# State carried every 64 positions instead of every 128 in a fused linear-attention and two-MLP kernel

### Which function is being tuned?

```python
for t in range(S):
    state = alpha[:, :, t, :, None] * state + np.einsum('bhd,bhe->bhde', k[:, :, t], v[:, :, t])
    y[:, :, t] = np.einsum('bhd,bhde->bhe', q[:, :, t], state)
...
h = x @ w_in                                      # 384 -> 2048
x = (np.maximum(h, 0.0) + alpha * np.minimum(h, 0.0)) @ w_out   # 2048 -> 384
...
out = ((x @ w1) * (x @ w2)) @ w3 @ w_out          # 384 -> 1024 -> 1024 -> 384
```

### Which lines change?

A chunk of 128 positions is split into two halves of 64, and the state is carried over each half: four steps in a unit (decay, then add K times V of the half), two VectorE instructions each. The seventh level, with its copied tile of scores, is gone, and a unit has seven visits. K is transposed for both chunks in every unit; K times V comes in two sets, in visits 0 and 1 of the next unit, and Q times the state in four. Scores go through three tiles instead of two. The visits are laid at every second place, 17 of them stand before the first tile. W_in is split in 8 pieces instead of 6, at earlier visits; W_out is split in the first tile alone. The last product of the kernel takes the high parts first. The order of the loads follows.

```diff
 ROWS = LANE + HD
-LEVELS = 7
-MASKED = LEVELS - 1
+SUBS = CHUNKS * 2
+LEVELS = 6
 VISITS = LEVELS + 1
+SCORES = 3
...
-STAGE = 1024
+STAGE = 768
...
@@ -40,11 +41,11 @@
 X3 = 16
 LINE = 512
 
-EARLY = 2 * VISITS + 2
-W3_AT = [0, 0, 0, 2] + [4, 4, 4, 3] * 3 + [3, 3]
-W_IN_AT = {8: 0, 10: 1, 12: 2, 14: 3, 16: 4, 17: 5}
-SLOTS = [0, 1, 3, 5, 7, 9, 10, 12, 14, 16, 18, 19, 21, 23, 25, 26]
-SPLIT_AT = (8, 14)
+EARLY = 2 * VISITS + 3
+W3_AT = [0, 0, 0, 2] + [4] * 13
+W_IN_AT = {6: 0, 7: 1, 8: 2, 10: 3, 11: 4, 12: 5, 13: 6, 14: 7}
+SLOTS = list(range(0, 4 * VISITS, 2))
+SPLIT_AT = (9, 14)
 X2_AT = (5, 6, 7)
 FIN = F2 - 1 + DK
 KV = SLOT
...
 def state_steps(u):
-    return sum(4 if carries(n) else 2 for n in range(u))
+    return sum(2 * SUBS if carries(n) else 2 * SUBS - 2 for n in range(u))
 
...
+    masks_sb, _ = at("masks_sb", [P, LEVELS, HALF], U8)
+    chunk_prod = [at(f"chunk_products{r}", [P, PAIRS // 2, CHUNKS, 2, 2])[0] for r in range(2)]
...
     vs, _ = at("v_rows_sb", [P, 2, BLOCKS, HD])
-    scores = [at(f"scores{r}", [P, 2, BLOCKS // 2, HALF])[0] for r in range(2)]
-    last, _ = at("last_scores_or_k_rows", [P, BLOCKS * ROWS])
-    last_scores = last[:, 0:2 * SLOT].rearrange("p (h c s) -> p h c s", h=2, c=BLOCKS // 2)
-    ktr = last[:, :].rearrange("p (c a r) -> p c a r", c=CHUNKS, a=PAIRS)
+    scores = [at(f"scores{r}", [P, 2, BLOCKS // 2, HALF])[0] for r in range(SCORES)]
+    ktr, _ = at("k_rows", [P, CHUNKS, PAIRS, ROWS])
     state_in = [at(f"state_in{r}", [P, PAIRS, HD])[0] for r in range(2)]
-    state_mid, _ = at("state_mid", [P, PAIRS, HD])
+    state_mid = [at(f"state_mid{c}", [P, PAIRS, HD])[0] for c in range(1, SUBS)]
     base[0] = (base[0] + LINE - 1) // LINE * LINE
     y3, _ = at("y_last_pair", [P, SPAN])
...
         def score_tile(l):
-            return scores[l % 2][:, :, :, :] if l < MASKED else last_scores
+            return scores[l % SCORES][:, :, :, :]
+
+        def state_before(u, c):
+            if c == SUBS:
+                return state_in[(u + 1) % 2]
+            return state_mid[c - 1] if c else state_in[u % 2]
 
...
             load_q(1)
-            load_w3(2)
-            load_v_low(1)
             load_w_in(0)
             load_w_in(1)
+            load_v_low(1)
             load_w3(3)
+            load_v_high(1)
             store_wp(0)
-            load_v_high(1)
+            load_w_in(2)
+            load_kb(2)
+            load_w_in(3)
             load_w3(4)
-            load_w_in(2)
...
+                if l == 2 and u:
                     pe.wait_ge(s_st, state_steps(u))
                 if u >= 2:
-                    pe.wait_ge(s_mask, MASKED * u + l)
+                    pe.wait_ge(s_mask, LEVELS * u + l)
                 elif l >= 2:
-                    pe.wait_ge(s_mask, MASKED * u + l - 1)
+                    pe.wait_ge(s_mask, LEVELS * u + l - 1)
...
-            if l < MASKED:
-                pe.wait_ge(s_mask, MASKED * u + l + 1)
-            else:
-                pe.wait_ge(s_scopy, u + 1)
+            pe.wait_ge(s_mask, LEVELS * u + l + 1)
             for c2 in range(BLOCKS // 2):
                 for n in range(2):
                     for par in range(2):
@@ -553,20 +558,27 @@
             pe.wait_ge(s_kr, LEVELS * (u + 1))
             if u == 0:
                 pe.wait_ge(s_const, 32)
-            for c in range(CHUNKS if carries(u) else 1):
+            for c in range(CHUNKS):
                 for a in range(PAIRS):
-                    mm = pe.transpose(sc[:, c, ROWS * a:ROWS * (a + 1)], kw[1][0:ROWS, cols(block_of(a, c))],
+                    mm = pe.transpose(sc[:, c, ROWS * a:ROWS * (a + 1)], kw[LEVELS % 2][0:ROWS, cols(block_of(a, c))],
                                       ident[0:ROWS, 0:ROWS])
                 mm.then_inc(s_tr, 1)
 
-        def k_v_product(pe, u):
-            pe.wait_ge(s_vrow, 16 * (u + 1))
-            for c in range(CHUNKS if carries(u) else 1):
-                pe.wait_ge(s_kt, transposed(u) + c + 1)
-                for a in range(PAIRS):
-                    for h in range(2):
-                        mm = pe.matmul(sc[lane(h), c, KV + HD * a:KV + HD * (a + 1)], ktr[:, c, a, lane(h)],
-                                       vs[:, h, block_of(a, c), :], start=True, stop=True)
+        def k_v_product(pe, u, c):
+            if c == 0:
+                pe.wait_ge(s_vrow, 16 * (u + 1))
+                pe.wait_ge(s_kt, 2 * u + 2)
+            else:
+                pe.wait_ge(s_st, state_steps(u) + 4)
+                if u + 1 < UNITS:
+                    pe.wait_ge(s_mask, LEVELS * (u + 1) + 1)
+            for a in range(PAIRS):
+                for n in range(2):
+                    for part in range(2 if c == 0 or carries(u) else 1):
+                        h = part ^ n
+                        steps = slice(HALF * part, HALF * (part + 1))
+                        mm = pe.matmul(sc[lane(h), part, KV + HD * a:KV + HD * (a + 1)], ktr[steps, c, a, lane(h)],
+                                       vs[steps, h, block_of(a, c), :], start=True, stop=True)
             mm.then_inc(s_ktv, 1)
 
...
                 pe.wait_ge(s_qu, LEVELS * (u + 1))
                 if third(u) == 0:
                     pe.wait_ge(s_si, u // THIRDS + 1)
+                else:
+                    pe.wait_ge(s_st, state_steps(u))
             else:
-                pe.wait_ge(s_st, state_steps(u) + 2)
-            held = state_mid if c else state_in[u % 2]
+                pe.wait_ge(s_st, state_steps(u) + 2 * c)
+            held = state_before(u, c)
+            half = slice(HALF * (c % 2), HALF * (c % 2 + 1))
             for a2 in range(PAIRS // 2):
                 for n in range(2):
                     for par in range(2):
                         h = par ^ n
-                        mm = pe.matmul(y_bank[par][lane(h ^ par), cols(2 * a2 + c)], held[lane(h), 2 * a2 + par, :],
-                                       qb[u % 2][lane(h), cols(block_of(2 * a2 + par, c))],
+                        mm = pe.matmul(y_bank[par][lane(h ^ par), cols(2 * a2 + c // 2)][:, half],
+                                       held[lane(h), 2 * a2 + par, :],
+                                       qb[u % 2][lane(h), cols(block_of(2 * a2 + par, c // 2))][:, half],
                                        start=False, stop=True, skip_group_check=True)
-            if c == 1:
+            if c == SUBS - 1:
                 mm.then_inc(s_qs, 1)
 
         def attention_pe(pe, u, k):
-            if k == 0 and u:
-                k_v_product(pe, u - 1)
-            if k == 1 and u:
-                q_state(pe, u - 1, 1)
+            if k < 2 and u:
+                k_v_product(pe, u - 1, k)
+            if k == 2 and u:
+                q_state(pe, u - 1, 3)
             if k < LEVELS and u < UNITS:
                 score_product(pe, u, k)
             if k == 0 and u:
                 q_state(pe, u - 1, 0)
-            if k == 2:
+            if k == 1 and u:
+                q_state(pe, u - 1, 1)
+                q_state(pe, u - 1, 2)
+            if k == 3:
                 scores_v(pe, u, 0)
-            if k >= 2:
-                scores_v(pe, u, k - 1)
-            if k == LEVELS:
+                scores_v(pe, u, 1)
+            if k == 4:
+                scores_v(pe, u, 2)
+            if k == 5:
+                scores_v(pe, u, 3)
+                scores_v(pe, u, 4)
+            if k == 6:
+                scores_v(pe, u, 5)
                 k_transposes(pe, u)
 
...
+            def last_out_block(f):
+                hi, lo = [w[:, f, :] for w in (wo_hi, wo_lo)]
+                x_h, x_l = ab_hi[f % 2][:, :], ab_lo[f % 2][:, :]
+                part = [slice(P * m, P * (m + 1)) for m in range(DK)]
+                for m in range(DK - 1):
+                    pe.matmul(acc_bank[m], hi[:, part[m]], x_h, start=False, stop=False)
+                    pe.matmul(acc_bank[m], lo[:, part[m]], x_h, start=False, stop=False)
+                pe.wait_ge(s_ablo, TILES * F2)
+                for m in range(DK - 1):
+                    pe.matmul(acc_bank[m], hi[:, part[m]], x_l, start=False, stop=True).then_inc(s_fin, 1)
+                three_passes(pe, acc_bank[DK - 1], [hi[:, part[DK - 1]], lo[:, part[DK - 1]]], [x_h, x_l], False, True)\
+                    .then_inc(s_fin, 1)
+
             def out_block(i, f):
                 n = F2 * i + f
                 if i == 0:
                     pe.wait_ge(s_wplo, f + 1)
                 pe.wait_ge(s_abhi, n + 1)
+                if n == TILES * F2 - 1:
+                    last_out_block(f)
+                    return
                 pe.wait_ge(s_ablo, n + 1)
                 for m in range(DK):
                     if f == 0:
...
-        def chunk_decay(u, c):
-            return chunk_prod[u % 2][0:ROWS, c, :].unsqueeze(2).to_broadcast([ROWS, PAIRS, HD])
+        def decayed_state(dve, u, c):
+
```

(154 more changed lines are left out.)

14 lines of the change are left out of this document (3 added, 11 removed).

### What did one profiled run look like?

The page is one execution under the profiler, slowest core; times in us unless marked ns, Lnnn a source line. Parts: engine busy times, 40 slices in busy tenths (PEclk is TensorE's granted clock), DMA queues, the critical chain, the costliest instruction groups (busy, mean ns, idle before and its releaser), DMA issues.

```text
span 899.6 us, 21517 instructions
## 1 busy us (share of the span) xinstructions
PE 876.4 (97%) x9312; PEld 697.9 (78%) x9312; DVE 408.6 (45%) x546; ACT 264.4 (29%) x461; POOL 300.3 (33%) x296
## 2 busy tenths in 40 slices
PE   3999999999999999999999999999999999999998
PEld 3665777877777877777778778887888888888886
DVE  3355666565566556565555535533222222223121
ACT  2334333323322333223223224222232222222212
POOL 5443565556554655465546323320000000000000
PEclk9999999999999999999999999999999999999999
DMA  9686233323122322232221014210100102020000
GB/s 312 205 270 222 93 118 94 114 96 112 58 70 93 116 63 65 93 111 64 64 93 51 2 40 125 86 45 27 36 35 2 70 1 70 1 71 1 36 0 36
DMA packets 26223, 73.30 MB, mean 81 GB/s; under 512 B 3937, under 2 KB 7713, under 8 KB 24897
## 3 DMA queue, kind: packets, MB, share of 16 engines
q1 hardware_dynamic: 26128, 71.92, 25.0%
HBM read 59.72 MB, written 11.01 MB: 79 GB/s over the span
## 4 chain that ended last, share of the span: by engine, by line
PE 92%; DVE 3%; issue 2%; DMA 1%; SPq 1%; ACT 1%; DVEq 0%; ACTq 0%
PE bank L265 15%; PE bank L266 14%; PE bank L267 14%; PE more_score_banks L265 8%; PE more_score_banks L266 7%; PE more_score_banks L267 7%; PE score_banks L524 5%; PE bank L546 4%; PE bank L616 4%; PE score_banks L267 4%; PE score_banks L265 4%; PE score_banks L266 4%; DVE q L728 1%; PE bank L584 1%; PE score_banks L558 1%
## 5 line engine op out<-in xcount | busy, mean ns | idle before, releaser
L912 POOL TENSOR_TENSOR g_lo<-g,g_hi 128x512 fp32r<-128x512 f32 x96 | 125.5, 1307 | 183.3 <-ACT g_hi L1010 183.2
L1010 ACT CAST g_hi<-g 128x512 fp32r<-128x512 f32 x96 | 59.6, 621 | 315.6 <-DVE g L809 315.6
L807 DVE TENSOR_SCALAR g<-bank,alpha_sb 128x512 f32<-128x512 f32 x96 | 72.0, 750 | 160.9 <-PE bank L267 160.7
L867 POOL TENSOR_TENSOR k_decayed<-k_decayed,products 112x512 f32<-112x512 f32 x72 | 95.6, 1328 | 95.4 <-PE score_banks L524 85.8
L265 PE MATMUL bank<-x_hi,w_in_hi 128*128 128x512 f32 x288 | 118.6, 412 | 2.3 <-DVE x_lo L768 1.8
L848 DVE TENSOR_TENSOR ab<-a_sb,bank 128x512 f32<-128x512 f32 x48 | 33.0, 688 | 186.6 <-PE bank L267 126.6
L266 PE MATMUL bank<-x_lo,w_in_hi 128*128 128x512 f32 x288 | 113.3, 393 | 0.0
L267 PE MATMUL bank<-x_hi,w_in_lo 128*128 128x512 f32 x288 | 112.7, 391 | 0.0
L728 DVE TENSOR_TENSOR q<-q,products 112x512 f32<-112x512 f32 x72 | 81.6, 1134 | 51.7 <-PE score_banks L524 44.4
L265 PE MATMUL more_score_banks<-g_hi,w_out_hi 128*128 128x512 f32 x192 | 78.9, 411 | 0.0
L266 PE MATMUL more_score_banks<-g_lo,w_out_hi 128*128 128x512 f32 x192 | 75.2, 392 | 0.0
(11 more groups left out here) (95 smaller groups left out, 1586.8 us busy)
## 6 DMA issues: line engine op xcount, KB each, us to landing
k_and_decay<-k_and_decay_columns SPq DMA_DIRECT2D x11, 896.0 KB
v_sets_sb<-v_sets SPq DMA_DIRECT2D x12, 768.0 KB, 5.6
v_sets_sb<-v_sets SPq DMA_DIRECT2D x12, 576.0 KB, 3.8
q<-q_columns SPq DMA_DIRECT2D x12, 448.0 KB, 4.8
v_rows_sb<-v_rows SPq DMA_DIRECT2D x12, 384.0 KB, 3.3
first_mlp_out<-x_out SPq DMA_DIRECT2D x18, 256.0 KB, 2.2
x_lo<-first_mlp_out SPq DMA_DIRECT2D x6, 768.0 KB, 4.8
out<-out_sb SPq DMA_DIRECT2D x18, 256.0 KB, 2.2
```

Source lines behind the costliest of these rows:

```text
L807: dve.tensor_scalar(t, h_bank[:, :], 0.0, alpha_sb[:, f:f + 1], ALU.min, ALU.mult).then_inc(s_neg, 1)
L867: pool.tensor_tensor(dst, src, f.unsqueeze(3).to_broadcast(list(src.shape)), ALU.mult).then_inc(s_ku, 1)
L912: pool.tensor_tensor(g_lo[n % RING][:, :], g[n % 2][:, :], g_hi[n % RING][:, :].bitcast(F32), ALU.subtract).then_inc(s_glo, 1)
L1010: act.copy(g_hi[n % RING][:, :], g[n % 2][:, :]).then_inc(s_ghi, 1)
```

### How long did it take before?

| what | value |
|---|---|
| median of three runs | 900.45 us |
| the profiled execution: time, span | 901.44 us, 899.6 us |
| TensorE busy | 876.4 us, 97% |
| VectorE, ScalarE, GpSimd busy | 408.6, 264.4, 300.3 us |
| mean granted clock of TensorE | 0.996 |
| TensorE busy, 0 to 40 us | 26.25 us |
| TensorE busy, 40 to 80 us | 40.00 us |
| TensorE busy, 80 to 120 us | 35.85 us |
| TensorE busy, 180 to 540 us | 359.88 of 360 us |
| TensorE busy, 540 to 900 us | 355.38 us |
| VectorE busy, 180 to 300 us | 69.97 us |
| VectorE q product (L728), mask (L738), by form up to 125 us | 1.025, 0.730 us each |
| split of W_in, of W_out on VectorE (L774, L781) | 1.236, 1.012 us each |
| end: last low part of ab (L852) | starts 893.29, takes 0.70 us; first matmul behind it starts 894.13 |

### What happened to the run time?

Faster: a run takes 1.5% less time than it did.

The kernel after took 887.44 us (median of four runs, 885.18 to 888.99) against 899.95 us of the kernel before, measured beside it; the ratio is 0.9848, with a 95% interval of 0.9821 to 0.9876. The forecast was 889.3 us, with a range of 885.5 to 894.5. The profiled executions differ by 13.6 us in span: 899.6 and 886.1 us.

The account below looks back on a forecast made before the run. TensorE, busy 876.4 of 899.6 us, was taken as the bound. Attention's 10.6 us, 0.8 at the end and 1 to 1.5 at the start, less 1.5 for stalls, gave about 11 us: 889.3 us, range 885.5 to 894.5.

Parts of the forecast that it names:

- Net 10.6 us from attention, TensorE being the bound: Attention work on TensorE in 12 units: 12.8 + 2.4 us removed, 1.8, 1.6 and 1.2 us added, net 10.6 us saved.
- The level and the visit that disappear: In each of 12 units, one level of seven saves 1.07 us (12.8 in all), one visit about 0.2 us (2.4).
- The last thirds: Four transposes added in each of four last thirds cost 1.8 us; their other added work perhaps 1 us more.
- K times V and Q times state cost about 2.8 us more in all: On TensorE, K times V in two sets, with last thirds' extra, adds 1.6 us; Q times state in four, 1.2 us.
- VectorE's state steps, four in one visit, about 3.3 us with the q product and the mask, just inside 4.1 us of large matmuls: In one visit, four VectorE steps of about 0.34 us each stay hidden, but overrun beside a split of W_out.
- 1 to 1.5 us back before the first tile, of some 4 us idle there: Before the first tile, earlier W_in splits and W_out splits moved from ahead of the second x split recover 1 to 1.5 us.
- The splits of W_out: Before the first tile, they no longer stand ahead of the second x split; part of the 1 to 1.5 us expected back.
- About 0.8 us at the end: At the kernel's end, the last product no longer waits for the 0.70 us low part, saving about 0.8 us.
- 1.5 us allowed for new stalls: Allowance of 1.5 us against the gain, for VectorE's added state steps and their overrun beside a split of W_out.
- The strongest way to slower: Longer VectorE visits and ScalarE's W_in waits delay TensorE 1.2 us per unit, 13 to 14 us, about 903 us; slower 0.05.

### Why the prediction came out right, and which of its steps did not

The kernel before took 899.95 us and the kernel after 887.44. The main cause is TensorE's own time. It was busy 97% of the span, so what the change took from it came off the end: each tile of the first MLP that carries two units of attention fell from 88.9 to 86.8 us on average over tiles 1 to 4. Two parts make that up, each measured alone. With 15 of the 16 score matmuls and 15 of the 16 products with V of the seventh level left out of the kernel before, and nothing else changed, a tile fell by 1.56 us. With one change from large to small matmuls and back put into every unit of the tiles of the kernel after, a tile grew by 0.67 us. 1.56 + 0.67 = 2.23 us against the 2.14 us measured; the matmuls that the first of these kernels kept, and what the change added, are in the small difference.

Point by point:

- "Net 10.6 us from attention, TensorE being the bound." Right in kind and a little low. That is 0.88 us a unit; tiles 1 to 4 gave 1.07 us for each of their units, at which ten units make 10.7 us. The level and the visit that disappear were priced about right, at 0.62 + 0.45 + 0.20 = 1.27 us a unit. The run with the added switch measured 0.33 us for a change, 0.20 us on the large matmul behind and 0.13 us on the first small product, but the 0.13 us were already in the 0.62 us, the price of scores at the head of a visit. The last thirds, the units that end a batch and now do the transposes and products that carry a state on, came as forecast: tile 2, which has none, fell by 2.45 us and tile 1, which has one, by 1.81 us.
- "K times V and Q times state cost about 2.8 us more in all." This is the term of the sum that was mis-sized, and most of the gap between 0.88 and 1.07 us. For a unit in mid-batch the rows show no added cost. Before, K times V took 0.85 us with 0.64 us of scores behind it; now it is two sets of 0.51 us with 0.49 us of scores behind: with the scores of the third visit, which headed their visit at 0.62 us, 0.85 + 0.64 + 0.62 = 2.11 us became 2 x (0.51 + 0.49) = 2.00 us. Q times state, with the scores behind it, was 0.44 + 0.58 + 0.47 = 1.49 us and is 0.22 + 0.45 + 0.37 + 0.49 = 1.53 us. Twice the matmuls at half the rows were no dearer. The Trainium skill says in "TensorEngine Tiling (Array Packing)", section "Key Properties", that different tiles of the array can work in parallel; these rows agree.
- "VectorE's state steps, four in one visit, about 3.3 us with the q product and the mask, just inside 4.1 us of large matmuls." This step failed, at a small price. The decays took 1.02 and 1.18 us in the tiles where 0.34 us had been put. From the start of the q product to the end of the last state step VectorE needs 3.1 us in the two units before the first tile, and 4.4 us in the six in tiles whose predecessor carries its state on. In these six the next scores of TensorE come some 0.17 us late, about 1 us in all. It is a reading of the traces; no run took these waits away.
- "1 to 1.5 us back before the first tile, of some 4 us idle there." This step failed. Of the idle time meant, only 1.84 us lay before the first tile; 1.81 and 0.50 us lay inside it. The wait just before the tile did fall from 1.84 to 0.61 us, but the first tile began at 86.75 us against 86.08 us: nothing came back in all, not even the 2 us or so of TensorE work that the first two units had saved. In the first visits TensorE now waits 1.2 us for VectorE's q product, which a product with V used to fill. A stop of 2.5 us falls at 27.6 us, behind large products that TensorE had run at full speed (2.78 us for eight records), and a stretch at 1.2 GHz follows in this profile. In a run with the same program up to its last matmuls this stretch is missing and the first tile begins at 83.24 us, so the start gives back between nothing and 3 us, by the execution. The spread of the kernel's runs fits this: 885.18, 886.93, 887.95 and 888.99 us had mean granted clocks of 1.000, 0.998, 0.997 and 0.996.
- What the forecast did not have is the first tile itself: 5.2 us shorter, 3.1 us more than the others. With three visits of the kernel before moved to later places alone, this tile fell by 3.8 us, and the kernel took 898.45 instead of 900.82 us. Two visits stood side by side, and the second waited for VectorE's mask of the first; a stretch at half the clock followed. The splits of W_out, which the forecast spoke of, are not the reason: put back in the old order they made this tile 0.67 us shorter, and the kernel took 885.25 us.
- "About 0.8 us at the end." Mis-sized: with the last product alone back in its old order the second MLP took 302.40 us for 302.31, so the new order is worth 0.1 us. Two banks are ready together late, ScalarE copies them one after the other in 1.07 us, and the span ends later behind the last copy. Another 0.35 us came from VectorE: its last product waited 0.40 us in the kernel before and 0.04 us in this run, and the cause stays open.
- "1.5 us allowed for new stalls." One of 1.2 us appeared in the first tile, where the activation stands behind a split of W_out on VectorE; with the 1 us behind the state steps it is 2.2 us.

So the total came close partly by errors that cancel, which is luck: the forecast's 11 us were 10.6 + 0.8 + 1 to 1.5 - 1.5, and the 13.6 us between the two profiles are 10.7 in the units of the five tiles, 3.1 more in tile 0, 0.4 in the second MLP, and 0.7 lost at the start. The strongest way to slower, waits of 1.2 us in each unit, came only in small: 0.17 us in six units.

### What carries over to other kernels?

Where one engine is busy nearly all the time, count a change in that engine's records, and count the switches between kinds of work with them, on both sides: the first large matmul behind small ones and the first small one behind large ones. Look for two pieces of dependent work that stand side by side only at an edge of a pipeline (here the first steps of the first tile); their cost does not show in the averages. A view of idle time can miss a short delay of an engine whose instructions overlap: compare the same piece in two units as well. Cut both traces at places that both programs have before saying where a difference comes from; here the stretches repeated within 0.1 us while whole runs spread over 4 us.

### What did the runs show of the hardware?

- A change between products on the full array and products on its corners costs 0.33 us in all: 0.20 us on the first large matmul behind, 0.13 us on the first small one. "TensorEngine Tiling (Array Packing)" of the Trainium skill, section "Key Properties", says that changing the tiling mode drains the array; the slower first record on either side agrees with it. Behind the transposes, which work on 112 rows and 112 columns, the large matmul took 0.24 us and not 0.43.
- TensorE stopped early in the kernel, which the profile calls "issue", at fixed records of the program: behind 220 matmul records in the three profiles of the kernel before and its variants (2.2 to 2.6 us), and behind 345 in all five of the kernel after and its variants (1.7 to 2.5 us). A shorter one, 0.5 us, stands behind 218 in two of these five. 345 - 218 are 127 matmuls and as many weight loads. The Trainium skill, "Runtime: NRT & Kernel Launch", section "Instruction fetch mechanics", says that instructions are refilled in blocks of 256 and that crossing into the next is mostly hidden. The distance comes near the block, and these stops were not hidden; that they are such crossings is not shown, and the kernel before has none that far behind its first. The DMA engines were 98% busy between 15 and 31 us in the kernel after.
- The granted clock fell to 1.2 GHz for a stretch in several profiles: in the first tile of the kernel before, after two waits of 1.8 us, and in the start of the kernel after, behind a stop of 2.54 us. Eight records took 4.47 us there and 2.78 us elsewhere. After the same stop it stayed at 2.4 GHz in two other executions (1.97 and 2.00 us long) and fell in two others (1.71 and 2.54 us), so the length of the stop alone does not decide. The Trainium skill, "TensorE: Matmul & The Clock Gate", section "What's actually happening", says that the clock follows how busy TensorE has been, which fits the falls.
- The same VectorE instruction, a decay of 112x192 elements, took 0.35 us in one visit and 1.02 or 1.18 us in others. The cause was not isolated.
